# Routing logits as nine more columns of a down product

### What does this kernel compute?

```python
def _moe_ref(x, w_a, w_b, w_out):          # x: 3072 x 384, w_a, w_b: 384 x 1536, w_out: 1536 x 384
    a = x @ w_a
    b = x @ w_b
    return (a * b @ w_out)

def _moe2_ref(x, w_skip, w_gate, w1, w2):  # 8 experts, w1: 384 x 1024, w2: 1024 x 384 each
    do_compute = x @ w_skip > 0
    out = x.copy()
    xc = x[do_compute]
    logits = xc @ w_gate
    e_idx = np.argmax(logits, axis=1)
    probs = softmax(logits)
    gate_w = probs[np.arange(len(xc)), e_idx]
    for e in range(E):
        mask = e_idx == e
        h = np.maximum(xc[mask] @ w1[e], 0.0)
        y[mask] = gate_w[mask, None] * (h @ w2[e])
    out[do_compute] = xc + y
    return out
```

### What was edited?

Since logits = (g @ w_out) @ w9, the program forms wro = w_out @ w9 once, on the chip, before the first slot: four parts of w_out are loaded into staging tiles, transposed, copied, and multiplied with `wr`. Its nine columns are copied beside each block of w_out in `wo`, so each down product has 393 columns and leaves the logits beside the rows in PSUM. The transposes of the rows, their copies and the logit products of the slots are gone. The routing batches become tiles 0 to 20 and 21 to 23; the loads of rows for the first batch stand behind the stores of slot NU - 1, the second batch takes its rows from where they were copied. In the expert stage the first rows' load stands ahead of the second expert's weights, and the overflow tables behind the first expert.

```diff
--- before.py
+++ after.py
@@ -55,6 +55,7 @@
...
 WO_BUFS = 3
+ROW_OUT = DM + E + 1
 LEAD = 4
@@ -110,8 +111,9 @@
         wah, wal, wbh, wbl = (sb(name, [P, KC, F1], F32R) for name in ("wah", "wal", "wbh", "wbl"))
-        wo = sb("wo", [P, WO_BUFS, DM])
+        wo = sb("wo", [P, WO_BUFS, ROW_OUT])
         wr = sb("wr", [P, KC, E + 1])
+        wro = sb("wro", [P, NF1, E + 1])
         qk2, gim, tp, vt = (shared[name] for name in ("qk", "gim", "tp", "vt"))
@@ -129,10 +131,10 @@
...
         x1 = sb("x1", [P, CU, DM])
-        x1t = sb("x1t", [P, KC, P])
         empty = gsb[:].rearrange("p n t -> p (n t)")[:, 0:ROW]
...
                                                                   qk2[:, 1, 0, 0:KC * F1 // 4], qk2[:, 1, 1, 0:KC * F1 // 4])]
+        wt = [[asb[:, 0], asb[:, 1], ysb[:]], [bsb[:, 0], bsb[:, 1], att[:, 0].rearrange("p a t -> p (a t)")[:, 0:DM]]]
         minus = sb("minus", [P, P], F32R)
@@ -142,11 +144,12 @@
...
         cnt, slot_int, ids = (shared[name] for name in ("cnt", "slot", "ids"))
-        BATCHES = ((0, NT - 2 * CU), (NT - 2 * CU, NT))
+        BATCHES = ((0, NT - CU), (NT - CU, NT))
         RANK = 5
         UP_A, UP_B, DOWN, SC, UB, KT = 0, 1, 2, 5, 6, 7
-        Y, XT, XR = SC, SC, UB
+        Y, XT = SC, SC
+        WT, WR = (0, 3), 6
         block = ctx.enter_context(nc.Block())
@@ -236,7 +239,10 @@
...
                     sp.wait_ge(s["w_turned"], n - len(stages) + 1)
-                part = (w_a, w_b)[n // 4].rearrange("(k p) f -> p k f", p=P)[:, :, n % 4 * (F1 // 4):(n % 4 + 1) * (F1 // 4)]
+                if n < 8:
+                    part = (w_a, w_b)[n // 4].rearrange("(k p) f -> p k f", p=P)[:, :, n % 4 * (F1 // 4):(n % 4 + 1) * (F1 // 4)]
+                else:
+                    part = w_out[(n - 8) * DM:(n - 7) * DM].rearrange("(k p) e -> p k e", p=P)
                 sp.dma_start(stages[n % len(stages)], part).then_inc(s["ld_part"][n % len(stages)], 16)
@@ -248,15 +254,15 @@
...
             load_real(1, 1)
-            for n in range(len(stages), 8):
+            sp.dma_start(wr[:], w9.rearrange("(k p) f -> p k f", p=P)).then_inc(s["ld_w"], 16)
+            for n in range(len(stages), 12):
                 load_part(n)
-            sp.dma_start(wr[:], w9.rearrange("(k p) f -> p k f", p=P)).then_inc(s["ld_w"], 16)
             sp.dma_start(ids[:], token_ids).then_inc(s["ld_ids"], 16)
-            sp.dma_start(wo[:, 0], w_out[0:P]).then_inc(s["ld_wo"][0], 16)
+            sp.dma_start(wo[:, 0, 0:DM], w_out[0:P]).then_inc(s["ld_wo"][0], 16)
             sp.wait_ge(s["pads_ready"], 2)
...
             move_last_pair(0, 0)
-            sp.wait_ge(s["w_turned"], 8)
+            sp.wait_ge(s["w_turned"], 12)
             load_keys(1, 1)
@@ -266,16 +272,15 @@
...
                 sp.dma_start(firsts[t * P:(t + 1) * P], src).then_inc(s["st_init"], 16)
-            def load_rows(batch):
-                a, z = BATCHES[batch]
-                z -= CU * batch
+            def load_rows():
+                a, z = BATCHES[0]
                 for t in range(CU):
...
                     rows_ = out[m * P:(m + dst.shape[1]) * P].rearrange("(n p) r -> p n r", p=P)
-                    sp.dma_start(dst[:, :, 0:DM], rows_).then_inc(s["ld_row"][batch], 16)
+                    sp.dma_start(dst[:, :, 0:DM], rows_).then_inc(s["ld_row"], 16)
             def slot(b, par):
@@ -291,11 +296,6 @@
...
                     sp.dma_start(expert_w1(shared), w1[0].rearrange("(k p) f -> p k f", p=P)).then_inc(s["ld_w1"], 16)
-                    sp.wait_ge(s["y_ready"], CU * NU)
-                    load_rows(0)
-                    sp.dma_start(expert_w2(shared), w2[0].rearrange("(k p) f -> p k f", p=P)).then_inc(s["ld_w2"], 16)
-                if static and u == NU:
-                    load_rows(1)
                 if not static or u >= 1:
@@ -304,6 +304,10 @@
...
                         sp.dma_start(dst, rows_of(u, t)).then_inc(s["st_out"][t], 16)
+                if static and u == NU - 1:
+                    sp.wait_ge(s["y_ready"], CU * NU)
+                    load_rows()
+                    sp.dma_start(expert_w2(shared), w2[0].rearrange("(k p) f -> p k f", p=P)).then_inc(s["ld_w2"], 16)
                 if not static or u < NU - 1:
@@ -350,10 +354,12 @@
...
                     pe.wait_ge(s["ld_wo"][f % WO_BUFS], 16 * (NF1 // WO_BUFS * u + (n - LEAD) // WO_BUFS + 1))
+                    pe.wait_ge(s["wr_in"], g + 1)
                     if f == 0:
                         at_least("o_copied", CU * u)
+                        at_least("lg_copied", CU * u)
                     for t in range(CU):
-                        mm = pe.matmul(ps[:, DOWN + t, 0:DM], gsb[:, n % 2, t * P:(t + 1) * P],
+                        mm = pe.matmul(ps[:, DOWN + t, 0:ROW_OUT], gsb[:, n % 2, t * P:(t + 1) * P],
                                        wo[:, f % WO_BUFS],
@@ -368,9 +374,6 @@
...
                         pe.wait_ge(s["ld_v"][par], 16 * (b + 1))
-                        at_least("xr_copied", CU * (u - 1))
-                        if not static or u >= 2:
-                            pe.wait_ge(s["lg_copied"], CU * (u - 1) + 1)
                     at_least("x_split", CU * u + j)
@@ -428,31 +431,6 @@
...
                     mm.then_inc(s["xt_ready"], 1)
-                def route_turn(t):
-                    n = CU * w + t
-                    pe.wait_ge(s["o_copied"], n + 1)
-                    if t == 0:
-                        pe.wait_ge(s["u_added"], 2 * CU * (u + 1) if has_att else 2 * CU * NU)
-                    else:
-                        pe.wait_ge(s["xr_copied"], n)
-                    for c in range(KC):
-                        mm = pe.transpose(ps[:, XR, c * P:(c + 1) * P], rows_of(u, t)[:, c * P:(c + 1) * P], ident)
-                    mm.then_inc(s["xr_ready"], 1)
-                def route_logits(t):
-                    n = CU * w + t
-                    if static and u == 1:
-                        pe.wait_ge(s["ld_w"], 16)
-                    pe.wait_ge(s["xr_copied"], n + 1)
-                    if t > 0:
-                        pe.wait_ge(s["lg_copied"], n + 1)
-                    for c in range(KC):
-                        mm = pe.matmul(ps[:, KT, 0:E + 1], x1t[:, c], wr[:, c],
-                                       start=(c == 0), stop=(c == KC - 1))
-                    mm.then_inc(s["lg_ready"], 1)
                 def ranks(batch):
@@ -515,11 +493,6 @@
...
                         down(n - 1)
-                    t = n - LEAD - 1
-                    if has_last and 1 <= t <= CU:
-                        route_logits(t - 1)
-                    if has_last and 0 <= t < CU:
-                        route_turn(t)
                     if static and u == NU - 1 and n == LEAD + 2:
@@ -537,10 +510,39 @@
...
                 mm.then_inc(s["w_turned"], 1)
+            def turn_out(n):
+                bank = WT[n % 2]
+                pe.wait_ge(s["ld_part"][n % len(stages)], 16 * (n // len(stages) + 1))
+                if n == 8:
+                    pe.wait_ge(s["w_split"], 8)
+                if n >= 10:
+                    pe.wait_ge(s["wt_copied"], KC * (n - 9))
+                for k in range(KC):
+                    for c in range(KC):
+                        mm = pe.transpose(ps[:, bank + k, c * P:(c + 1) * P], stages[n % len(stages)][:, k, c * P:(c + 1) * P], ident)
+                mm.then_inc(s["w_turned"], 1)
+            def out_logits(n):
+                pe.wait_ge(s["wt_copied"], KC * (n - 7))
+                for k in range(KC):
+                    f = KC * (n - 8) + k
+                    for c in range(KC):
+                        mm = pe.matmul(ps[:, WR, f * (E + 1):(f + 1) * (E + 1)], wt[n % 2][k][:, c * P:(c + 1) * P], wr[:, c],
+                                       start=(c == 0), stop=(c == KC - 1))
+                mm.then_inc(s["wr_made"], 1)
             pe.wait_ge(s["ld_const"], 16)
...
                 rest_of_weights(n)
-            pe.wait_ge(s["w_split"], 8)
+            pe.wait_ge(s["ld_w"], 16)
+            for n in range(8, 12):
+                turn_out(n)
+                if n > 8:
+                    out_logits(n - 1)
+            out_logits(11)
+            pe.wait_ge(s["wr_copied"], 1)
             slots_of(slot, NU)(pe)
@@ -625,12 +627,17 @@
...
                         at_least("down_done", g + 1 - (WO_BUFS - 1))
-                        act.dma_start(wo[:, nxt % WO_BUFS], w_out[nxt * P:(nxt + 1) * P])\
+                        act.copy(wo[:, nxt % WO_BUFS, DM:], wro[:, nxt]).then_inc(s["wr_in"], 1)
+                        act.dma_start(wo[:, nxt % WO_BUFS, 0:DM], w_out[nxt * P:(nxt + 1) * P])\
                            .then_inc(s["ld_wo"][nxt % WO_BUFS], 16)
...
                     act.wait_ge(s["down_done"], NF1 * u)
+                    for t in range(CU):
+                        n = CU * w + t
+                        dst = lg[:, n] if static else lg[:, bass.ds(n, 1)].rearrange("p o e -> p (o e)")
```

(67 more changed lines are left out.)

### What did one profiled run look like?

How to read it: one execution, slowest core, us unless ns; L and a number is a source line. 1 busy time by engine, 2 the same in 40 slices (tenths; PEclk the granted TensorE clock), 3 DMA queues, 4 the chain that set the end, 5 groups by cost and what they waited for, 6 DMA issues and landing times. The chain is left out here.

```text
span 1002.1 us, 15807 instructions
## 1 busy us (share of the span) xinstructions
PE 903.6 (90%) x5728; PEld 798.1 (80%) x5728; DVE 674.9 (67%) x1421; ACT 375.6 (37%) x756; POOL 145.8 (15%) x142
## 2 busy tenths in 40 slices
PE   1728799999999999999999999999999980999997
PEld 0417688888888888888888888888898860999997
DVE  5976598779679777967896786788222006576671
ACT  5642135225513532452353155224212122455450
POOL 1000012012101200210121012012011543001101
PEclk9955589999999999999999999999999985899999
DMA  9525322061126205120620432011127225356640
GB/s 242 132 48 174 77 68 61 17 166 48 40 56 135 64 17 143 56 58 27 157 64 25 95 95 64 16 49 45 35 102 270 71 77 179 124 186 233 225 153 26
DMA packets 56805, 98.23 MB, mean 98 GB/s; under 512 B 8374, under 2 KB 48456, under 8 KB 56720
## 3 DMA queue, kind: packets, MB, share of 16 engines
q1 hardware_dynamic: 40480, 73.93, 27.1%
q10 hardware_dynamic: 13680, 18.68, 6.5%
q0 software_dynamic: 2560, 4.51, 1.2%
HBM read 79.96 MB, written 15.77 MB: 96 GB/s over the span
## 5 line engine op out<-in xcount | busy, mean ns | idle before, releaser
L1198 POOL TENSOR_TENSOR s_gsb<-s_asb,s_bsb 128x384 f32<-128x384 f32 x96 | 101.7, 1059 | 693.6 <-ACT s_bsb L623 693.6
L356 PE MATMUL ps<-s_wo,s_gsb 128*128 128x384 f32 x576 | 200.7, 487 | 0.0
L356 PEld LDWEIGHTS ps<-s_wo,s_gsb 128*128 128x128 f32 x576 | 106.3, 190 | 53.1 <-POOL s_gsb L1198 0.3
L342 PE MATMUL ps<-s_xh,s_wah 128*128 128x384 f32 x288 | 80.1, 387 | 1.4 <-DVE s_xl L1083 1.2
L623 ACT COPY s_asb<-ps 128x384 f32<-128x384 f32 x96 | 45.6, 475 | 84.1 <-PE ps L342 79.2
L384 PE MATMUL ps<-s_qk 48*128 48x128 f32 x384 | 43.7, 306 | 36.0 <-DVE s_qk L973 19.1
L1076 DVE TENSOR_TENSOR s_att<-ps,con 128x512 f32<-128x512 f32 x48 | 30.9, 686 | 64.7 <-PE ps L384 64.7
L342 PE MATMUL ps<-s_xh,s_wbh 128*128 128x384 f32 x288 | 68.7, 347 | 0.6 <-ACT s_bsb L623 0.6
L384 PEld LDWEIGHTS ps<-s_qk 48*128 48x128 f32 x384 | 32.2, 204 | 45.7 <-issue 25.7
L623 ACT COPY s_bsb<-ps 128x384 f32<-128x384 f32 x96 | 45.4, 473 | 60.3 <-PE ps L342 60.3
L342 PE MATMUL ps<-s_xh,s_wbl 128*128 128x384 f32 x288 | 66.1, 338 | 0.0
(11 more groups left out here) (221 smaller groups left out, 1958.8 us busy)
## 6 DMA issues: line engine op xcount, KB each, us to landing
s_wo<-in_w_out ACTq DMA_DIRECT2D x95, 192.0 KB, 2.4
s_tp<-in_w SPq DMA_DIRECT2D x8, 1536.0 KB, 6.8
s_gim<-in_w SPq DMA_DIRECT2D x8, 1536.0 KB, 7.2
s_vt<-in_v_t SPq DMA_DIRECT2D x8, 576.0 KB, 6.4
out_rows<-s_x SPq DMA_DIRECT2D x21, 192.0 KB, 5.2
s_gim<-in_aim_t SPq DMA_DIRECT2D x16, 216.0 KB, 3.4
s_gre<-in_are_t SPq DMA_DIRECT2D x16, 216.0 KB, 4.4
s_qk<-in_k_t SPq DMA_DIRECT2D x16, 216.0 KB, 4.0
```

The costliest lines, as they stand in the source:

```text
L342: mm = pe.matmul(ps[:, bank, 0:TG], w_[:, c, f * P:(f + 1) * P], x_[:, of, c], start=(i == 0), stop=(i == len(products) - 1))
L356: mm = pe.matmul(ps[:, DOWN + t, 0:DM], gsb[:, n % 2, t * P:(t + 1) * P], wo[:, f % WO_BUFS], start=(f == 0), stop=(f == NF1 - 1))
L1198: pool.tensor_tensor(gsb[:, x % 2], asb[:, x % 2], bsb[:, x % 2], ALU.mult).then_inc(s["g_ready"], 1)
```

### How fast was the old version?

| what | value |
|---|---|
| median of the runs | 1002.84 us |
| the profiled execution | 1003.96 us, span 1002.1 us |
| TensorE matmul busy | 903.6 us (90%) |
| VectorE busy | 674.9 us (67%) |
| ScalarE busy | 375.6 us (37%) |
| GpSimd busy | 145.8 us (15%) |
| granted TensorE clock, mean | 0.939 |
| last down product ends, first expert product starts | about 818 us, 854.32 us |

### Did it help?

Run time went down by 1.5%.

The kernel after takes 988.92 us (median of four runs, 985.61 to 989.99), the one before 1002.44 us beside it; the ratio is 0.9852 with an interval of 0.9818 to 0.9887. The kernel is faster, by 13.5 us between the medians (13.9 between the two profiled executions), where 31 were forecast; the whole interval stays within 2% of the kernel before. The profiled execution took 989.99 us, its span is 988.2 us.

What follows compares the result with a forecast made beforehand. TensorE was taken to set the pace between about 100 and 815 us, with a serial path after the last down product. 1003 less 18 (middle) less 13 (tail) gave 972 us, range 963 to 984.

Steps and rivals of the forecast that it cites:

- the middle: Between about 100 and 815 us: routing of 21 of 24 token tiles leaves TensorE's stream, giving 18 us net.
- the tail: After the last down product: a serial path gets shorter logits, fewer scatters and earlier row loads, giving 13 us.
- the start: Before the first slot: added transposes, products and copies mostly hide behind VectorE's chain, costing 0 to 3 us.
- The step that failed first: Between about 100 and 815 us: TensorE sets the pace, busy 98.86 of 100 us against VectorE's 81.47.
- The term for what was removed: In TensorE's stream: routing takes about 1.1 us a tile, so removing 21 tiles saves 23 us.
- The wider down products: In each down product: 393 columns for 384, nine more on 200.7 us busy, costing 4.7 us.
- The mechanism: Before the first slot: ScalarE's in-order queue, held by late w_out parts, delays that slot by 20 us.
- The logits: After the last down product: three small copies, about 0.5 us, replace transposes, copies and logit passes, saving 7.4 us.
- three scatters fewer: After the last routing: waiting scatters fall from six to three, at 1.43 us each or more, saving 4.3 us.
- the gate sums: At the end: taking these off and loading the first rows ahead of weights gives 1 to 2 us together.
- That GpSimd might end last: After the last down product: GpSimd's work is only moved, so it may end last; no size given.

### Why was the prediction wrong?

The forecast was 972 us, from 1003: 18 us from the middle, 13 from the tail, 0 to 3 lost at the start, of which the sum took none. The kernel took 988.92.

The step that failed first is the one that says what sets the pace in the middle. It was read off busy shares: TensorE 98.86 us of 100, VectorE 81.47, hence each us taken from TensorE should be a us of the kernel. In truth TensorE was as close to a wait on VectorE's chain as to its own limit. A slot here is the attention of three tiles with twelve steps of up and down products; in it VectorE also prepares the next slot. With 1.8 us of useless work added to that preparation in each slot of the kernel before, and nothing else changed, that kernel took 13.8 us more, and each slot rose by 1.8 us. VectorE is busy 91% of the part of a slot that prepares the next one and 71% of the part with the attention, and the two make the 81. ScalarE's squares wait for that chain, and in ScalarE's queue the copy of an up product waits behind them; in the kernel before this copy was ready 0.2 us ahead of TensorE's need. TensorE, rid of the routing, reached the place sooner and waited there: its idle time before the product that needs this copy went from 0.6 to 4.1 us, and the product's groups start up to 1.23 us behind the group ahead of them, for 0.52.

The Trainium skill, Perfetto Trace Analysis, section Identifying the Most-Contended Engine, says that the busy time of matmuls is not a good measure of how near a kernel is to its limit, since matmuls are pipelined, and to take the share of peak FLOPs and the weight loads' busy share instead. In this case's trace the weight loads were busy 85.87 us in the stretch where the matmuls showed 98.86; no run here tests which of the two measures better.

The term for what was removed was too large as well, by less. One tile's routing was put at 1.1 us, 23 us for 21 tiles; it held TensorE's stream 0.86 us, 18.1 in all. The row that it came from lies in the tail, where the six logit passes held 0.69 us for 0.59 in a slot, and 0.41 us were put on top for transposes that hold 0.28. In the last twelve steps, where no next slot is prepared and no such chain runs, the removal gave 2.28 us net for one slot's three tiles; seven times that is 16.0 for the 18 forecast. The six slots before gave 5.1 together, 0.85 each for 2.28, so 8.6 us are missing there. 4.2 of them came back when ScalarE's squares and inverses were issued half a step later (984.82 us): three of the six slots then gained their 2.3 in full, and the second to the fourth 0.8 each. The rest lies, as far as the runs show, on the same path from VectorE: with 1.8 us added to its chain in that kernel too, each slot rose by 1.6. Whether it is VectorE's work or ScalarE's order that keeps it there stays open.

The wider down products were sized at 4.7 us and show as 4.3. The twelve small copies a slot that put the nine columns beside `w_out` were not in the forecast; the three slots that gained in full have them too.

At the start the forecast allowed 0 to 3 us, because TensorE was busy only 5.71 us and ScalarE 11.31 of 25. It cost 5.8 in the profiled execution, and 3.3 to 8.1 in four kernels with the same start. The mechanism had been named, ScalarE's queue held ahead of its squares, and its size was off: what holds the queue is not late loads but TensorE's new transposes and nine-column products at half clock, which the copies wait for. With the squares issued ahead of the copies of the last two turned parts of `w_out`, and all work kept, the kernel took 982.86 us.

The tail was forecast at 13 us and gave 14.4. The logits cost 7.6 us less (8.01 to 0.45 between the last product and the first routing instruction). From the expert stage's first scatter to its last it is 8.3 us before (834.20 to 842.46) and 3.1 after (827.01 to 830.06), 5.2 less for three scatters fewer; 4.3 were put down. The landing and the read of the rows took 9.0 us before (842.46 to 851.47) and 5.9 after (830.06 to 835.91), 3.2 less with the roundings; 1 to 2 had been put down for it and the gate sums. From the first routing instruction to the first of these scatters it is 9.4 us now and 7.9 before, so 1.5 went back, although VectorE's own part is 1.5 shorter: the expert stage starts 2.6 us behind GpSimd's last scatter of the first batch. That GpSimd might end last had been named, and no price was put on it. So the tail's total came out near its forecast partly by luck, as larger gains on the scatters and the rows met a loss that had no term. The part that was least valued is the order of the loads: with the second expert's weights in front again and the tables ahead of the first expert, the new kernel took 995.29 us, 6.4 more.

The experts took 1.7 us more, 149.4 for 147.8, a loss that the forecast did not have. In the kernel with the squares half a step later, whose expert code is the same, they took 147.5, so this is not shown to be a cost of the change; it was not followed up.

The main cause of the outcome, then: the gain of 13.9 us between the profiled executions is the tail's 14.4, and the middle's 6.9 is eaten by the start's 5.8 and the experts' 1.7. The middle gave 6.9 for 18 mainly because the path from VectorE's chain through ScalarE's queue to TensorE had no slack left, shown by the 13.8 us that 1.8 us a slot cost in the kernel before; 2 of the missing 11 us are the term's own size.

### What carries over to other kernels?

Two engines can hold the pace between them, and a busy share of 81% doesn't rule it out: look for the queue in which a wait on one engine's chain stands ahead of what the other needs, and at how many tenths of a us the copy is early. Before work is taken off the busiest engine, add a little to the next one: what of it does not show in the time is the slack that you can hope for. When setup work goes into an in-order queue, put what waits for another engine behind what the next stage's chain needs; here that was 6 us for moving two groups of three copies. And a transfer that ends a stage should be issued before the large loads of the next: with it behind them the kernel took 6.4 us more here.

### What did the hardware show beside this?

A VectorE instruction took longer while GpSimd computed. In one slot of the kernel after, the same operation of 128x294 elements in the spreads took 0.47 us at 319.32 and 1.17 us at 321.93, where GpSimd's product ran from 321.63 to 322.77. The Trainium skill, SBUF — State Buffer, section Terms, has VectorE and GpSimd share a port pair that one of them holds for a whole instruction while the other is blocked. The longer one ended at 323.10, 0.33 us behind GpSimd's product, which fits a wait for it, though no run here was made for it. The same pair is in the kernel before (0.47 us at 314.19 and 1.16 at 316.80, with a GpSimd product from 316.50 to 317.63). A slot has twelve such products; how many of them lengthen VectorE's chain was not counted.

The clock granted to TensorE between 50 and 75 us is 0.50, the lower level of 1.2 GHz, with 18.89 us of 25 busy in the kernel after as with 5.71 before. In the kernel after it fell between 49 and 50 us (1.00 in the us before, 0.71 in this one, 0.50 behind it), although TensorE had been busy without a gap since 47.65, with passes of nine columns for the most part. Nine transposes there take 2.16 us for 1.15 ahead of it:

```profile
46.15 1.15 PE L523 MATMUL ps<-con,s_vt 128*128 128x128 f32 x9
...
49.92 2.16 PE L523 MATMUL ps<-con,s_qk 128*128 128x128 f32 x9
```
